# Moving the softmax division and the high parts of gated activations from VectorE to ScalarE, in a fused attention and two-network kernel

### What does this kernel compute?

```python
def _attn_ref(q, k, v, n_sink, window):          # 2 x 8 heads, 768 tokens, 64 wide
    scores = scale * np.matmul(q, k.transpose(0, 1, 3, 2))
    keep = is_sink | in_window                   # 4 sinks, a window of 128
    scores = np.where(keep, scores, -1000000000.0)
    a = np.exp(scores - np.max(scores, axis=-1, keepdims=True))
    a = a / (np.sum(a, axis=-1, keepdims=True) + 1e-09)
    return np.matmul(a, v)

def _moe_ref(x, w_in, w_out):                    # 1536 tokens, 512 -> 2048 -> 512
    h = x @ w_in
    return (h * (1.0 / (1.0 + np.exp(-1.702 * h)))) @ w_out

def _moe2_ref(x, w_gate, w_val, w_out):          # 512 -> 1536 -> 512
    return (1.0 / (1.0 + np.exp(-(x @ w_gate))) * (x @ w_val)) @ w_out
```

### Which lines change?

- In the chunks ScalarE normalises (at offset 3, after VectorE's inverse), VectorE no more.
- In the early stage the exponential is written to the score's PSUM bank, over the scores already masked into SBUF, and VectorE normalises from there. The scores take three banks in turn (5, 0, 4); the score of unit u waits until unit u - 3 is normalised.
- The gate writes its result in place in PSUM; ScalarE makes `g_hi` from there (`g_high`), VectorE `g_lo`, two quanta after the gate. Products that reuse these banks wait for `g_ready` in place of `gate_done`.
- In the chunks `weigh` moves to offset 1, two slots after the score (`W_LAG`), with the result's parts at offset 2; the loads and splits of values follow by one unit.

```diff
-OFF_SCORE, OFF_NORMALISE, OFF_TRANSPOSE, OFF_WEIGH = 0, 2, 3, 6
-OFF_SPLIT, OFF_PT, OFF_X = 1, 4, 7
+OFF_SCORE, OFF_WEIGH, OFF_NORMALISE, OFF_TRANSPOSE = 0, 1, 2, 3
+OFF_SPLIT, OFF_X, OFF_PT = 1, 2, 4
+T_LAG, W_LAG = 1, 2
...
-        early = Flow(CHUNK_UNITS, 2, 3, 4, 5, [5, 0], [6, 1], [O_BANK, 2], fillers=2)
+        early = Flow(CHUNK_UNITS, 2, 3, 4, 5, [5, 0, 4], [6, 1], [O_BANK, 2], fillers=2)
...
-                act.activation(probs[:, u % 3, :], scores[:, u % 2, :], ACT.Exp, scale=-1.0,
+                to = ps[:, s_bank(u), 0:KC] if u < CHUNK_UNITS else probs[:, u % 3, :]
+                act.activation(to, scores[:, u % 2, :], ACT.Exp, scale=-1.0,
...
+            def normalise(u):
+                act.wait_ge(inverted, u + 1)
+                act.wait_ge(transposed, u - 2)
...
+                act.activation(probs_sink[:, g, h * NS:h * NS + NS], probs[:, u % 3, 2 * P:KC], ACT.Copy,
+                               scale=inverse[:, u % 2:u % 2 + 1])
+                act.activation(probs_n[:, u % 3, :], probs[:, u % 3, 0:2 * P], ACT.Copy,
+                               scale=inverse[:, u % 2:u % 2 + 1]).then_inc(normalised, 1)
+            def g_high(step):
+                r = step % PER_CHUNK
+                act.wait_ge(gate_done, step + 1)
+                wait_step_over(act, step - 2)
+                act.activation(g_hi[:, step % 2, :], ps[:, gated_bank(r), :], ACT.Copy).then_inc(g_hi_done, 1)
...
+                    if off == OFF_TRANSPOSE and n < CHUNK_UNITS:
+                        normalise(u)
...
+                        if r < LAST_UP or r == PER_CHUNK - 1:
+                            if j == KT + 2 and step + 1 < STEPS:
+                                g_high(step + 1)
+                        elif r > LAST_UP and j == 2 * KT + 1:
+                            g_high(step + 1)
...
-                dve.tensor_scalar(probs_sink[:, g, h * NS:h * NS + NS], probs[:, u % 3, 2 * P:KC],
+                dve.tensor_scalar(probs_sink[:, g, h * NS:h * NS + NS], ps[:, s_bank(u), 2 * P:KC],
...
-                dve.tensor_scalar(probs_n[:, u % 3, :], probs[:, u % 3, 0:2 * P],
+                dve.tensor_scalar(probs_n[:, u % 3, :], ps[:, s_bank(u), 0:2 * P],
...
+                dve.scalar_tensor_tensor(ps[:, bank, :], squashed[:, step % 2, :], 1.0, ps[:, bank, :], ALU.add, ALU.mult).then_inc(gate_done, 1)
...
-                dve.tensor_copy(g_hi[:, slot, :], gated[:, slot, :]).then_inc(g_hi_done, 1)
                 dve.wait_ge(g_hi_done, step + 1)
...
+                dve.tensor_tensor(g_lo[:, slot, :], ps[:, gated_bank(step % PER_CHUNK), :], g_hi[:, slot, :].bitcast(F32),
+                                  ALU.subtract).then_inc(g_ready, 1)
...
                 if u < CHUNK_UNITS:
-                    wait_from(pe, masked, u - 1)
+                    wait_from(pe, normalised, u - 2)
...
-                    wait_from(pe, gate_done, step if r == 0 else step - 1)
+                    wait_from(pe, g_ready, step if r == 0 else step - 1)
...
-                    if off == OFF_TRANSPOSE and n > 0:
-                        transpose(u - 1)
-                    if off == OFF_WEIGH and n > 0:
-                        weigh(u - 1)
+                    if off == OFF_TRANSPOSE and 0 <= n - T_LAG < CHUNK_UNITS:
+                        transpose(u - T_LAG)
+                    if off == OFF_WEIGH and n >= W_LAG:
+                        weigh(u - W_LAG)
```

More of the change, by code:

```diff
@@ L73, in parts_at @@
         return []
-    return [(off, n) for n in range(CHUNK_UNITS + 1) for off in range(8) if slot_base(n) + off == q]
+    return [(off, n) for n in range(CHUNK_UNITS + W_LAG) for off in range(8) if slot_base(n) + off == q]
 class Flow:
@@ L197, in build @@
         softmax_steps = sem("softmax_steps")
+        inverted = sem("inverted")
         normalised = sem("normalised")
@@ L496, in attention_at @@
                             qk_high_parts(u // GROUP + 1)
[L497 removed]
+                        if u % GROUP == 2:
                             v_high_part(u // GROUP + 1)
[L499 to L502, removed]
+                    if off == OFF_X and n >= W_LAG and (u - W_LAG) % GROUP == GROUP - 1:
+                        x_high((u - W_LAG) // GROUP)
+                    if off == OFF_TRANSPOSE and n < CHUNK_UNITS:
+                        normalise(u)
+                    if off == OFF_PT and 0 <= n - T_LAG < CHUNK_UNITS:
+                        transposed_high(u - T_LAG)
             for c in range(NCH):
@@ L516, in _ @@
                         attention_at(c, first_quantum(c, r) + j)
+                    if r == LAST_UP:
+                        g_high(step + 1)
                 copy_even(c, 2)
@@ L579, in gate, with g_low @@
             def gate(step):
-                r, slot = step % PER_CHUNK, step % 2
                 dve.wait_ge(squash_done, step + 1)
                 dve.wait_ge(hidden_done, step + 1)
-                bank = H_BANKS[r % 2] if r < F1 else VALUE_BANK
-                dve.scalar_tensor_tensor(gated[:, slot, :], squashed[:, slot, :], 1.0, ps[:, bank, :], ALU.add, ALU.mult).then_inc(gate_done, 1)
-            def split_gated(step):
+                bank = gated_bank(step % PER_CHUNK)
+                dve.scalar_tensor_tensor(ps[:, bank, :], squashed[:, step % 2, :], 1.0, ps[:, bank, :], ALU.add, ALU.mult).then_inc(gate_done, 1)
+            def g_low(step):
                 slot = step % 2
-                dve.wait_ge(gate_done, step + 1)
-                wait_step_over(dve, step - 2)
-                dve.tensor_copy(g_hi[:, slot, :], gated[:, slot, :]).then_inc(g_hi_done, 1)
                 dve.wait_ge(g_hi_done, step + 1)
-                dve.tensor_tensor(g_lo[:, slot, :], gated[:, slot, :], g_hi[:, slot, :].bitcast(F32), ALU.subtract).then_inc(g_ready, 1)
+                dve.tensor_tensor(g_lo[:, slot, :], ps[:, gated_bank(step % PER_CHUNK), :], g_hi[:, slot, :].bitcast(F32),
+                                  ALU.subtract).then_inc(g_ready, 1)
             def y_low(c, m):
@@ L641, in _ @@
             gate(0)
-            split_gated(0)
+            g_low(0)
             def attention_at(c, q):
@@ L652, in attention_at @@
                         invert(u)
-                        normalise(u)
                         if u + 1 == TPS * H:
                             k_sinks(1)
-                    if off == OFF_PT and n > 0:
-                        pt_low(u - 1)
-                    if off == OFF_X and n > 0 and (u - 1) % GROUP == GROUP - 1:
-                        x_low((u - 1) // GROUP)
-                        if u == TPS * H:
+                    if off == OFF_X and n >= W_LAG and (u - W_LAG) % GROUP == GROUP - 1:
+                        x_low((u - W_LAG) // GROUP)
+                        if u - W_LAG + 1 == TPS * H:
                             v_sinks(1)
+                    if off == OFF_PT and 0 <= n - T_LAG < CHUNK_UNITS:
+                        pt_low(u - T_LAG)
             for c in range(NCH):
@@ L671, in _ @@
                                 gate(step + 1)
-                                split_gated(step + 1)
+                            if j == KT + 3:
+                                g_low(step + 1)
                         elif LAST_UP < r < PER_CHUNK - 1:
@@ L675, in _ @@
                                 gate(step + 1)
-                                split_gated(step + 1)
+                            if j == 2 * KT + 2:
+                                g_low(step + 1)
                         if r == PER_CHUNK - 1 and j == quanta_of(c, r) - 1:
@@ L773, in gate @@
                     pe.wait_ge(w_ready, step + 1)
-                    pe.wait_ge(gate_done, step - 1)
+                    pe.wait_ge(g_ready, step - 1)
                     pe.wait_ge(squash_done, step)
@@ L783, in value @@
                 if k == 0:
-                    pe.wait_ge(gate_done, step)
+                    pe.wait_ge(g_ready, step)
                 last = from_x(VALUE_BANK, step, DM, k)
@@ L846, in _ @@
                     if k == 0:
-                        pe.wait_ge(masked, early.units)
+                        pe.wait_ge(normalised, early.units)
                     hidden(0, k)
```

21 lines of the change are left out of this document (13 added, 8 removed).

### What does the profiler show before the change?

One profiled execution on the slowest core, in us unless ns is written; L12 is line 12 of the kernel. 1 busy time (PEld: TensorE's weight loads), 2 busy tenths in 40 slices (PEclk: granted clock), 3 DMA queues, 4 the chain that ended last, 5 costly groups with the idle time before them and its releaser, 6 DMA issues.

```text
span 767.7 us, 10351 instructions
## 1 busy us (share of the span) xinstructions
PE 704.5 (92%) x3632; PEld 563.2 (73%) x3632; DVE 430.0 (56%) x1032; ACT 310.1 (40%) x643; POOL 320.2 (42%) x167
## 2 busy tenths in 40 slices
PE   6777999998889988999999899998999999999998
PEld 5566777776667767787777667776778888788886
DVE  6898577777755544367877765645433323431212
ACT  4776434435344424343444444443423232422221
POOL 2563335345435425243543543542324443534330
PEclk9999999999999999999999999999999999999999
DMA  6322332342322322133225242320114324422101
GB/s 204 108 70 84 117 114 68 111 145 102 109 106 80 98 75 96 35 132 123 69 97 165 82 123 97 113 80 29 55 55 137 103 91 145 143 83 83 41 1 55
DMA packets 23795, 73.38 MB, mean 96 GB/s; under 512 B 3616, under 2 KB 3616, under 8 KB 23744
## 3 DMA queue, kind: packets, MB, share of 16 engines
q1 hardware_dynamic: 23744, 72.73, 29.0%
HBM read 69.57 MB, written 3.15 MB: 95 GB/s over the span
## 4 chain that ended last, share of the span: by engine, by line
PE 62%; DVE 21%; issue 8%; ACT 7%; SPq 1%; DMA 0%; ACTq 0%; DVEq 0%
PE ps L746 15%; PE ps L748 15%; PE ps L747 15%; DVE probs_sink L565 6%; DVE pt_lo L550 3%; DVE probs_n L567 3%; PE ps L731 3%; PE ps L812 3%; PE ps L813 3%; PE ps L814 3%; DVE g_hi L591 2%; DVE g_lo L593 2%; ACT probs L427 2%; DVE gated L584 2%; ACT pt_hi L437 1%
## 5 line engine op out<-in xcount | busy, mean ns | idle before, releaser
L372 POOL TENSOR_TENSOR w_lo<-w_raw,w_hi 128x1024 fp32r<-128x1024 f32 (+1 forms) x84 | 241.4, 2874 | 335.3 <-ACT w_hi L421 335.3
L746 PE MATMUL ps<-x_hi,w_hi 128*128 128x512 f32 x480 | 194.8, 406 | 0.7 <-DVE x_lo L577 0.3
L747 PE MATMUL ps<-x_lo,w_hi 128*128 128x512 f32 x480 | 188.7, 393 | 0.0
L748 PE MATMUL ps<-x_hi,w_lo 128*128 128x512 f32 x480 | 188.3, 392 | 0.0
L421 ACT ACTIVATE w_hi<-w_raw 128x1024 fp32r<-128x1024 f32 (+1 forms) x84 | 104.3, 1242 | 173.2 <-PE ps L748 105.1
L584 DVE SCALAR_TENSOR_TENSOR gated<-squashed,ps 128x512 f32<-128x512 f32 x84 | 57.3, 682 | 146.6 <-PE ps L748 84.5
L748 PEld LDWEIGHTS ps<-x_hi,w_lo 128*128 128x128 f32 x480 | 90.6, 189 | 20.1
L746 PEld LDWEIGHTS ps<-x_hi,w_hi 128*128 128x128 f32 x480 | 90.8, 189 | 16.3 <-issue 1.1
L747 PEld LDWEIGHTS ps<-x_lo,w_hi 128*128 128x128 f32 x480 | 91.0, 190 | 14.2
L565 DVE TENSOR_SCALAR probs_sink<-probs,inverse 128x4 f32<-128x4 f32 x96 | 85.8, 893 | 2.6 <-DVE inverse L559 0.3
L427 ACT ACTIVATE probs<-scores,neg_max 128x260 f32<-128x260 f32 x96 | 48.7, 507 | 86.7 <-DVE neg_max L540 86.2
(11 more groups left out here) (73 smaller groups left out, 1035.5 us busy)
## 6 DMA issues: line engine op xcount, KB each, us to landing
w_raw<-in_w SPq DMA_DIRECT2D x36, 768.0 KB, 4.3
w_raw<-in_w SPq DMA_DIRECT2D x48, 512.0 KB, 3.3
q_raw<-in_q_t SPq DMA_DIRECT2D x48, 128.0 KB, 3.7
k_raw<-in_k_t SPq DMA_DIRECT2D x48, 128.0 KB, 3.5
v_raw<-in_v_t SPq DMA_DIRECT2D x12, 256.0 KB, 3.5
out_x<-out_sb SPq DMA_DIRECT2D x12, 256.0 KB, 2.9
v_sink_raw<-in_v_sink SPq DMA_DIRECT2D x2, 160.0 KB, 2.7
k_sink_raw<-in_k_sink SPq DMA_DIRECT2D x4, 8.0 KB, 2.1
```

The costliest lines, as they stand in the source:

```text
L372: pool.tensor_tensor(w_lo[:, slot, 0:n], w_raw[:, slot, 0:n], w_hi[:, slot, 0:n].bitcast(F32), ALU.subtract).then_inc(w_ready, 1)
L746: pe.matmul(ps[:, bank, :], hi, act_hi, start=first, stop=False)
L747: pe.matmul(ps[:, bank, :], hi, act_lo, start=False, stop=False)
L748: return pe.matmul(ps[:, bank, :], lo, act_hi, start=False, stop=last)
```

### How long did it take before?

| | us |
|---|---|
| median of 3 runs (lowest to highest) | 768.0 (766.9 to 769.53) |
| the profiled execution | 769.46 |
| its span, first to last instruction | 767.7 |
| TensorE busy in the span | 704.5 (92%) |
| VectorE / ScalarE / GpSimd busy | 430.0 / 310.1 / 320.2 |
| mean granted TensorE clock | 0.988 |

### What did the forecast say?

TensorE's work was taken to bound chunk 2, its waits on `pt_lo` to lengthen chunks 0 and 1. 769.5 - 48.8 (chunks) + 13.9 (early stage) = 734.6; less 1.5, 733 us for the median, range 720 to 751.

### What happened to the run time?

Change in run time: -4.6%.

The changed kernel takes 732.53 us (median of 4 runs, 731.83 to 733.86) beside 767.52 for the kernel before on the same chip: a ratio of 0.9542, 95% interval 0.9519 to 0.9565. The prediction was 733.0, range 720 to 751. The profiled execution took 732.62 us, its span is 730.8.

The account below looks back on a forecast made before the run.

Parts of the forecast that it names:

- Undisturbed chunks: Chunks: one in which nothing waits takes 219.6 us, so chunk 0 loses 27.7 us and chunk 1 24.5.
- The 2.2 us per chunk that I left for late chains: Chunks 0 and 1: allowance for late gate chains at a chunk's end, including 0.9 us for clashes that couldn't be placed.
- This edit alone covers it: Chunks 0 and 1: weighing five quanta (3.4 us) behind splitting covers the longest wait of 2.5 us.
- The counted round of ScalarE: Up-projection slots of the chunks: ScalarE's work takes 5.7 to 7.3 us, mean 6.2, against TensorE's 6.5; fits barely.
- The rival of ScalarE pacing: Chunks: ScalarE's round passes 6.5 us in up-projection slots, 30 slots 0.5 us late; 748 us, chance 15%.
- the score's exposed time: Early stage: the score waits for normalising, 0.61 us in three of four slots, some 22 slots; 13.4 us lost.
- less held: Early stage: VectorE's normalising no longer held by GpSimd; about 2 us saved.
- PSUM's price: Early stage: normalising reads PSUM more slowly, 2.6 us, less small holds that go; 1 us lost.
- the clock: Early stage: TensorE at the slow clock after waits, some 1 us a slot; 1.5 us lost.
- The hidden score: Early stage: `pt_hi` rather than the score bounds most slots, so the early loss is 4 us; 724 us, chance 12%.
- a wide spread of the slow clock: Early stage: most slots at 1.2 GHz, 30 slots x 0.55 = 16 us; 749 us, chance 9%.
- VectorE held all the same: Chunks: `w_lo` still catches the gate into PSUM or low part, 56 steps lose about 0.3 us; 742 us, chance 6%.

### Why was the prediction right, and where its steps were off?

**Undisturbed chunks.** 219.6 was counted, 220.3 measured, and 220.2 to 220.3 in every version with late weighing where both normalising and the cast have left VectorE and ScalarE has no copies added. (The 24 in 5.44 / 24 are single matmuls, not products; the count of 816 is of matmuls too, so the sum stands.) The 2.2 us per chunk that I left for late chains are 0.7. In chunk 0 TensorE's matmuls wait twice, 0.68 us for the chain at `LAST_UP` (0.8 counted) and 0.43 near the chunk's end (0.5 counted; the profile names no releaser there); the 0.9 for clashes was not needed. So chunks 0 and 1 gained 3.0 us more than forecast and chunk 2 0.4 less. In the profiles the whole gain is 36.9 us, where 34.9 were forecast; between the medians it is 35.0, since the profiled execution of the kernel before took 1.9 us more than the median it is compared with. That the forecast comes within 0.5 us is partly luck.

**Late weighing.** "This edit alone covers it" was wrong. It covers `weigh`, worth 39.6 us alone. The step that failed: I compared the hold with five quanta up to weighing and did not look who else waits. The score of the next slot waits for `pt_lo` three to four quanta behind it (2.0 to 2.7 us), and holds of 3.5 us pass that: 3.2 us of chunk 0. Transposes wait for a mask that stands behind a held cast, 1.4, and a down-projection for `g_lo`, 1.4. The total came out right because both held kinds also left VectorE, which I had priced at nothing for itself: it is worth 12 us, given late weighing. That the parts were changed together is what made the total right, so there the hit is luck.

**Normalising and the high part.** Every duration was inside its bounds: 292 and 495 ns, issued 0.2 apart, 0.6 us the pair; the gate into PSUM 690 ns and the low part 691 (0.69 taken), the high part 597. Up-projection slots take 6.38 to 6.5, every fourth 6.66. The counted round of ScalarE, 6.2 against 6.5, was too high, and "barely" wrong: it leaves 0.3 us a slot, where tanh's wait alone is 8.3 us in some 13 slots, 0.6 each, and two copies of 0.4 us make these slots no longer. (Its terms add up to 5.2 at the lower end, not 5.7.) Its spread holds: in the up-projection the third copy is felt mainly in the slots with query and key splits, where the round was counted highest, 7.3. The rival of ScalarE pacing did not occur. Added work is felt first in the second network, for which I had counted no round.

**Early exponentials.** 13.9 us were forecast, 14.5 came. Four terms made it: the score's exposed time (13.4), less held (-2), PSUM's price (+1), the clock (+1.5). VectorE's waits for the score are 17.3 us in 23 slots. In the 15 where the clock is full the bracket is 0.60 to 0.67, 0.62 on average; in the other eight, at the slow level, it is 0.89 to 1.24 (0.89 for the slot at 46.27, whose two score matmuls took 0.54 and 0.42 us instead of 0.36 and 0.28). So exposure is 23 x 0.62 = 14.3 us and the clock adds 3.0, twice the 1.5 of the forecast. But VectorE already waited for scores in the kernel before (13 to 89.5 us), which the forecast left out:

```profile
DVE guarded L555 <- PE ps L704: 1.8, 3, 0.7
```

VectorE's work up to the first score of the chunks fell by 1.9 us (58.3 to 56.5), where my two middle terms have 1, and its wait for `x_hi` grew by 1.0 (6.4 to 7.4). 14.3 + 3.0 - 1.8 - 1.9 + 1.0 = 14.6, and 14.5 was measured: the mechanism was the one forecast, and part of the nearness is that errors of 1 to 2 us cancel. The run with four banks shows how little the work decides: the same 56 us, and a stage 13.5 us shorter.

Of the operations themselves, groups of VectorE, 20 to 103 us, against the earlier trace rows:

```profile
L604 DVE TENSOR_SCALAR probs_n<-ps,inverse 128x256 f32<-128x256 f32 x29 | 13.7, 474 | 0.0
...
L602 DVE TENSOR_SCALAR probs_sink<-ps,inverse 128x4 f32<-128x4 f32 x29 | 6.1, 211 | 0.0
```

`probs_n` rose by 0.13 us and not by 0.08, `probs_sink` fell by 0.26. Between 4 and 256 elements a row lie 263 ns from PSUM, 1.04 ns an element; from SBUF, unheld, about 0.12 us (0.23 and 0.35 in the trace of late weighing alone), 0.47 an element. The Trainium skill, "VectorE: DVE Perf Modes", section "Why PSUM operands drop a tier", says that an operand in PSUM keeps fp32 work at the single rate, since the doubled one reads through both SBUF ports. The trace agrees: the ratio is 2.2.

**The rivals.** The hidden score (724) did not occur, nor did a wide spread of the slow clock, though it did spread: a mean of 0.89 over 91 us is some 20 us at 0.50, where 0.93 over 76 is some 10. VectorE held all the same did not occur: no gate or low part of chunks 0 and 1 passed 0.70 us. The Trainium skill, "SBUF — State Buffer", section "SBUF: two separate sides", names two kinds that take the shared pair, an operation in a two-port mode and one with two SBUF inputs; the cast at 276.03 and the subtraction at 277.24 are one of each, and both are held. The same subtraction with one operand in PSUM takes 0.69 us at most in these chunks, inside GpSimd's operations too (218.35).

### What carries over to other kernels?

Before pricing a longer lag as full cover, list everyone who waits for the late value or for what is queued behind it; the nearest of them decides, which need not be the one whose wait the profile shows. When several operations are late by one cause, taking one away may bring nothing until the last is gone, so try them together before dropping any. And a buffer that carries one more stage of a pipeline is held one step longer: count when its next writer may start, and give it one more buffer or leave the stage where it was (here 15 us).

### What did the runs show of the hardware that was not expected?

- The granted clock in a profile is not a price by itself: one window of 220.3 us stands at 0.95 in the version with the old early stage and at 1.00 in the kernel after, and both take 220.30 us with TensorE busy 219.17 and 219.18. The 0.95 is read in every stretch of ten microseconds of that window, so it is no slow stretch averaged in.
- An exponential of 128x260 written to PSUM takes 476 ns, to SBUF 509 in the same stage put back: writing to PSUM was the quicker.
- A four-element operation on VectorE was held up to 2.71 us, by a GpSimd operation of 3.51, and the operation queued behind it 1.46 more while another GpSimd operation followed.
- ScalarE's Copy with a scale from memory issues every 0.2 us behind a four-element one and about 0.4 us apart at 256 (three in 1.29 us), while each lasts 495 ns.
